# Filler matmuls in attention's first tiles, a reordered routing stage, and one loop for the experts' groups

## The edit

At the start, `ones` is written first, and TensorE issues 7 fillers on it as soon as it is there; in chunk 0, 8 fillers stand behind each tile's `exponents`. In routing, DVE builds 16 blocks of `in_low` instead of 17 and ACT 8 instead of 7; ACT's square root of the norms moves behind these and behind the first split of `w1`. GpSimd issues one indirect load of row 0 (its index tile is zeroed) into the fourth buffer of `xin` as soon as attention's rows are stored, and the counts waited for on that buffer rise by 16. TensorE has 8 fillers instead of 3 ahead of the first gathered tile. The first block of `up` orders its matmuls so that those on `x1_lo` come last, and the group waits only for `x1_hi` and the first `x1_lo` at its start. The loop over groups has 9 passes: pass 0 only transposes the first group's rows and issues fillers, pass i computes group i - 1, and the surplus groups stand inside the body, entered in the last pass alone.

```diff
     EARLY = TILES - B + 1
-    BY_DVE = 17
+    BY_DVE = 16
     assert 2 + C <= FULL
...
     STATES = B + TILES - (B - 1)
-    FOR_PE, FOR_DVE, SETUP = 5, 7, 16
+    FOR_WARMTH, FOR_PE, FOR_DVE, SETUP = 1, 6, 8, 16
 
...
         sp_eng.wait_ge(zero_written, 32)
+        sp_eng.wait_ge(xin_loaded[TB - 1], 32)
         for j in range(1, NT):
-            if j == 2:
-                sp_eng.wait_ge(xin_loaded[TB - 1], 16)
             begin = sp_eng.value_load(tile_begin[0:1, j:j + 1], min_val=0, max_val=TOKENS)
...
 
+        pool.memset(ones[:, :], 1.0).then_inc(const_ready, 1)
         for i in range(2):
...
         pool.memset(tri[:, :], 1.0).then_inc(const_ready, 1)
-        pool.wait_ge(const_ready, 4)
+        pool.wait_ge(const_ready, 5)
         pool.affine_select(out=ident[:, :], in_=ident[:, :], compare_op=ALU.not_equal, fill=1.0, base=0,
...
                            pattern=[[1, P]], channel_multiplier=-1).then_inc(const_ready, 1)
-        pool.memset(ones[:, :], 1.0).then_inc(const_ready, 1)
         for b in range(B):
...
             pool.memset(none[:, :], 0)
+            pool.memset(place_row[:, :], 0)
             pool.memset(every[:, :], 1.0)
...
             pool.wait_ge(x_stored[b], 16 * C + 16)
+        pool.wait_ge(const_ready, SETUP)
+        pool.indirect_dma_start(out=xin[:, TB - 1, :], out_offset=None, in_=xd,
+                                in_offset=bass.IndirectOffsetOnAxis(ap=place_row[:, 0:1], axis=0)).then_inc(xin_loaded[TB - 1], 16)
         pool.wait_ge(token_ready, 1)
...
                     pool.wait_ge(x1T_done, j * TB - TB + t + 1)
-                    if t == TB - 1:
-                        pool.wait_ge(xin_loaded[t], j * 16)
+                if t == TB - 1:
+                    pool.wait_ge(xin_loaded[t], j * 16 + 16)
                 pool.indirect_dma_start(out=xin[:, t, :], out_offset=None, in_=xd,
...
 
-        act.wait_ge(ssq_ready, TILES)
-        act.activation(r["norm"][:, :], ssq_all[:, :], ACT.Sqrt).then_inc(norm_ready, 1)
         act.wait_ge(low_known, 1)
...
         act.activation(in_low[:, BY_DVE:, :], off[:, :, :], ACT.Relu, bias=1.0, scale=-1.0).then_inc(rest_ready, 1)
-        for i in range(PAIRS):
+        w1_high(0, 0)
+        act.wait_ge(ssq_ready, TILES)
+        act.activation(r["norm"][:, :], ssq_all[:, :], ACT.Sqrt).then_inc(norm_ready, 1)
+        for i in range(1, PAIRS):
             w1_high(0, i)
...
     def _(pe):
+        def keep_warm(n, to=5):
+            for _ in range(n):
+                pe.matmul(bank[to][:, 0:P], ones[:, :], ones[:, :], start=True, stop=True)
+
+        pe.wait_ge(const_ready, FOR_WARMTH)
+        keep_warm(7, 7)
         pe.wait_ge(const_ready, FOR_PE)
...
                     exponents(m - 1, (b - 1) % B, early=first and b < 2)
+                    if first:
+                        keep_warm(8, 7)
                 if not (first and b < 2):
...
 
-        def keep_warm(n):
-            for _ in range(n):
-                pe.matmul(bank[5][:, 0:P], ident[:, :], ones[:, :], start=True, stop=True)
-
         chunk(0, first=True)
...
         pe.transpose(bank[6][0:TILES, 0:P], r["token"][:, :], ident[:, :]).then_inc(tokenT_done, 1)
-        keep_warm(3)
+        keep_warm(8)
 
         def transpose_tile(j, t):
-            pe.wait_ge(xin_loaded[t], j * 16 + 16)
+            pe.wait_ge(xin_loaded[t], j * 16 + (32 if t == TB - 1 else 16))
             for k in range(KM):
...
                 cols = slice(P * f, P * f + P)
+                if f == 0:
+                    for w in (w1_hi, w1_lo):
+                        for k in range(KM):
+                            pe.matmul(bank[0][:, 0:n], w[:, k, cols], x1_hi[:, k, 0:n], start=(k == 0 and w is w1_hi), stop=False)
+                    pe.wait_ge(x1l, j * TB + -(-n // P))
+                    for k in range(KM):
+                        last_op = pe.matmul(bank[0][:, 0:n], w1_hi[:, k, cols], x1_lo[:, k, 0:n], start=False, stop=(k == KM - 1))
+                    last_op.then_inc(up_done, 1)
+                    continue
                 for k in range(KM):
...
         def group(j, n, i):
-            pe.wait_ge(x1l, j * TB + -(-n // P))
+            pe.wait_ge(x1l, j * TB + 1)
+            pe.wait_ge(x1h, j * TB + -(-n // P))
             up(j, n)
             if i is not None:
-                wide = pe.value_load(tile_wide[0:1, bass.ds(i + 1, 1)], min_val=0, max_val=1)
+                wide = pe.value_load(tile_wide[0:1, bass.ds(i, 1)], min_val=0, max_val=1)
             pe.wait_ge(y_copied, j * KM + 1)
...
             if i is not None:
-                with pe.If(i < FULL - 1):
+                with pe.If(i < FULL):
                     for t in range(TB - 1):
...
 
-        transpose_tile(0, 0)
-        keep_warm(1)
-        transpose_tile(0, 1)
-        keep_warm(2)
-        pe.wait_ge(groups_ready, 1)
-        more = pe.value_load(tiles_used[0:1, 2:3], min_val=0, max_val=NT - FULL)
-        first_wide = pe.value_load(tile_wide[0:1, 0:1], min_val=0, max_val=1)
-        transpose_tile(0, 2)
-        transpose_fourth(0, first_wide)
-        keep_warm(3)
-        with pe.Fori(0, FULL) as j:
-            chosen = pe.value_load(tile_wide[0:1, bass.ds(j, 1)], min_val=0, max_val=1)
-            with pe.If(chosen < 1):
-                group(j, 3 * P, j)
-            with pe.If(chosen > 0):
-                group(j, TW, j)
-        with pe.If(more > 0):
-            with pe.Fori(0, NT - FULL) as extra:
-                with pe.If(extra < more):
-                    for t in range(TB):
-                        transpose_tile(extra + FULL, t)
-                    group(extra + FULL, TW, None)
-
+        with pe.Fori(0, FULL + 1) as i:
+            with pe.If(i > 0):
+                j = i * (FULL - 1) // FULL
+                chosen = pe.value_load(tile_wide[0:1, bass.ds(j, 1)], min_val=0, max_val=1)
+                with pe.If(chosen < 1):
+                    group(j, 3 * P, i)
+                with pe.If(chosen > 0):
+                    group(j, TW, i)
+                with pe.If(i > FULL - 1):
+                    more = pe.value_load(tiles_used[0:1, 2:3], min_val=0, max_val=NT - FULL)
+                    with pe.If(more > 0):
+                        with pe.Fori(0, NT - FULL) as extra:
+                            with pe.If(extra < more):
+                                for t in range(TB):
+                                    transpose_tile(extra + FULL, t)
+                                group(extra + FULL, TW, None)
+            with pe.If(i < 1):
+                transpose_tile(0, 0)
+                keep_warm(1)
+                transpose_tile(0, 1)
+                keep_warm(2)
+                transpose_tile(0, 2)
+                pe.wait_ge(groups_ready, 1)
+                wide = pe.value_load(tile_wide[0:1, 0:1], min_val=0, max_val=1)
+                transpose_fourth(0, wide)
+                keep_warm(3)
 
...
         link(dve.tensor_scalar(r["start"][:, :], r["start"][:, :], 1.0 / P, -1.0 / P, ALU.mult, ALU.add))
+        dve.wait_ge(xin_loaded[TB - 1], 32)
         dve.scalar_tensor_tensor(out=place_row[:, :], in0=r["low"][:, :], scalar=float(TILES), in1=r["start"][:, :],
```

## The program it belongs to

```python
# attention: q, k, v, f_logit are (4, 8, 768, 48)
f = 1.0 / (1.0 + np.exp(-f_logit))
for t in range(S):
    state = f[:, :, t, :, None] * state + np.einsum('bhd,bhe->bhde', k[:, :, t], v[:, :, t])
    y[:, :, t] = np.einsum('bhd,bhde->bhe', q[:, :, t], state)
x = y.transpose(0, 2, 1, 3).reshape(3072, 384)

# experts: emb (8, 384), w1 (8, 384, 1024), w2 (8, 1024, 384)
xn = x / (np.linalg.norm(x, axis=-1, keepdims=True) + 1e-06)
en = emb / (np.linalg.norm(emb, axis=-1, keepdims=True) + 1e-06)
logits = xn @ en.T / tau
expert_idx = np.argmax(logits, axis=1)
gate_w = softmax(logits)[np.arange(N), expert_idx]
for e in range(E):
    mask = expert_idx == e
    out[mask] = gate_w[mask, None] * (np.maximum(x[mask] @ w1[e], 0.0) @ w2[e])

# feed-forward: w_a, w_b (384, 1536), w_out (1536, 384)
result = ((out @ w_a) * (out @ w_b)) @ w_out
```

## Baseline

| | before |
|---|---|
| median time (lowest to highest of 3) | 802.32 us (802.14 to 802.35) |
| the profiled execution: time, span | 801.86 us, 800.6 us |
| PE busy | 781.9 us, 98% of the span |
| DVE, ACT, POOL busy | 527.2, 379.3, 143.4 us (66%, 47%, 18%) |
| share of the chain that ended last | PE 95%, ACT 2%, DVE 1%, issue 1%, DMA 1% |
| PE busy from 0 to 5, 5 to 10, 10 to 15 and 15 to 20 us | 0.35, 2.07, 4.05, 5.00 us |
| PE busy from 135 to 140, 140 to 145 us | 3.25, 3.92 us |
| granted PE clock from 140 to 145, 145 to 148, 148 to 151, 151 to 154 us | 0.61, 0.50, 0.50, 0.94 |

### Profiler output for the unedited kernel

How to read it: one execution, slowest core, us unless ns; L and a number is a source line. 1 busy time by engine, 2 the same in 40 slices (tenths; PEclk the granted TensorE clock), 3 DMA queues, 4 the chain that set the end, 5 groups by cost and what they waited for, 6 DMA issues and landing times.

```text
span 800.6 us, 14741 instructions
## 1 busy us (share of the span) xinstructions
PE 781.9 (98%) x5244; PEld 709.3 (89%) x5245; DVE 527.2 (66%) x922; ACT 379.3 (47%) x720; POOL 143.4 (18%) x209
## 2 busy tenths in 40 slices
PE   5999999899999999999999999999999999999998
PEld 4899987699999999998888888888888888888898
DVE  6788887757454543647878888666766765676542
ACT  4777774546444454535444445332443443344232
POOL 5544441413324123100000001000200100010021
PEclk9999999799999999999999999999999999999999
DMA  9777761664533442531111111101210210120011
GB/s 217 183 206 199 199 210 53 158 200 168 187 119 117 157 143 93 198 116 31 53 39 41 41 40 61 57 21 40 79 33 27 66 55 20 40 80 20 0 40 40
DMA packets 60094, 77.02 MB, mean 96 GB/s; under 512 B 12785, under 2 KB 49678, under 8 KB 58894
## 3 DMA queue, kind: packets, MB, share of 16 engines
q1 hardware_dynamic: 55694, 65.37, 27.3%
q0 software_dynamic: 4352, 11.04, 4.4%
HBM read 66.92 MB, written 9.48 MB: 95 GB/s over the span
## 4 chain that ended last, share of the span: by engine, by line
PE 95%; ACT 2%; issue 1%; DVE 1%; DMA 1%; POOL 0%; ACTq 0%; DVEq 0%
PE sums L1184 9%; PE high_banks L1184 9%; PE sums L1125 9%; PE low_banks L1114 7%; PE scores L1114 7%; PE scores L1178 6%; PE scores L1177 6%; PE scores L1174 6%; PE low_banks L1174 5%; PE low_banks L1178 5%; PE low_banks L1177 5%; PE high_banks L1125 4%; PE scores L952 4%; PE sums L968 3%; PE high_banks L941 3%; PE sums L959 2%
## 5 line engine op out<-in xcount | busy, mean ns | idle before, releaser
L658 POOL DMA_INDIRECT out<-out_sb,placed x24 | 25.0, 1042 | 444.2 <-ACT out_sb L872 438.3
L861 ACT ACTIVATE part<-scores 128x512 f32<-128x512 f32 x72 | 43.0, 598 | 129.1 <-DVE part L1661 86.0
L1548 DVE TENSOR_TENSOR wab_lo<-wab_raw,wab_hi 128x640 fp32r<-128x640 f32 x72 | 59.0, 820 | 11.9 <-ACT wab_hi L793 11.9
L867 ACT ACTIVATE h_hi<-held 128x512 fp32r<-128x512 f32 x72 | 43.3, 626 | 48.1 <-DVE held L1657 36.3
L1670 DVE TENSOR_TENSOR h_lo<-held,h_hi 128x512 fp32r<-128x512 f32 x72 | 49.1, 685 | 18.6 <-ACT h_hi L867 18.6
L1532 DVE SCALAR_TENSOR_TENSOR h_lo<-low_banks,h_hi 128x432 fp32r<-128x432 f32 x32 | 19.3, 605 | 54.8 <-ACT h_hi L780 54.6
L793 ACT ACTIVATE wab_hi<-wab_raw 128x640 fp32r<-128x640 f32 x72 | 52.6, 732 | 1.9 <-DVE wab_raw L1543 1.9
L1174 PE MATMUL low_banks<-direct_hi,wab_hi 128*128 128x512 f32 x132 | 51.4, 390 | 0.4 <-DVE mixed_lo L1573 0.4
L1178 PE MATMUL low_banks<-direct_hi,wab_lo 128*128 128x512 f32 x132 | 51.7, 391 | 0.0
L1177 PE MATMUL low_banks<-yT_lo,wab_hi 128*128 128x512 f32 x132 | 51.6, 391 | 0.0
L861 ACT ACTIVATE part<-low_banks 128x512 f32<-128x512 f32 x36 | 21.5, 597 | 60.0 <-DVE part L1661 38.3
(11 more groups left out here) (264 smaller groups left out, 2187.7 us busy)
## 6 DMA issues: line engine op xcount, KB each, us to landing
wab_raw<-in_wab SPq DMA_DIRECT2D x36, 384.0 KB, 3.6
w_raw<-in_w SPq DMA_DIRECT2D x8, 1536.0 KB, 6.5
w_raw<-in_w SPq DMA_DIRECT2D x32, 384.0 KB, 4.5
tok<-in_tok SPq DMA_DIRECT2D x48, 192.0 KB, 3.2
qk_all<-in_chan SPq DMA_DIRECT2D x48, 192.0 KB, 3.3
xd<-xst SPq DMA_DIRECT2D x24, 192.0 KB, 1.9
wout_raw<-in_wout SPq DMA_DIRECT2D x1, 1536.0 KB, 6.5
wout_raw<-in_wout SPq DMA_DIRECT2D x1, 768.0 KB, 4.4
```

Of the source, the lines that this page charges most:

```text
L861: act.activation(to[:, :], of[:, :], ACT.Copy).then_inc(kept, 1)
L867: act.activation(h2_hi[h2_at(s)][:, :], held[home[order[s]]][:, :], ACT.Copy).then_inc(h2h, 1)
L1548: dve.tensor_tensor(wab_lo[n % 2][:, blocks, :], wab_raw[n % 2][:, 6 * part:6 * part + 5, :], wab_hi[n % 2][:, blocks, :].bitcast(fp32), A ...
```

## On the chip

The kernel now needs 1.1% more time.

The kernel became slower: 811.25 us (median; 810.97 to 812.24, 4 runs) against 802.34 us (802.14 to 802.44, 4 runs). The ratio is 1.0114, with a 95% interval of 1.0098 to 1.0130. I had forecast 797.8 us.

The account below looks back on a forecast made before the run. The prediction took TensorE to bound the kernel, with 95% of the chain that ended last. Its terms, 2.6 + 0.8 + 0.5 + 0.6 = 4.5 us, gave 797.8 us, range 795.0 to 800.6.

Parts of the forecast that it names:

- the empty pass lies under the wait for the gather: Loop over groups: pass 0 was to be hidden while TensorE waits for gathered rows; no time was charged.
- the passes change nothing afterwards: Loop over groups: after the empty pass, the new loop form was to cost or gain nothing.
- Fillers in attention: Chunk 0: fillers on `ones` were to raise TensorE's speed before the first tile and remove DVE's waits; about 2.6 us.
- three terms: Routing: table load moved 0.8 us, earlier indirect load 0.5 us, more fillers with a start without the last `x1_lo` 0.6 us.
- Moving the table load: Routing: the inverting matmuls' 0.65 us wait for `in_low` was to go; about 0.8 us with the block taken from DVE.
- The early indirect load: Routing: the gather, begun about 1 us after the index is written, was to deliver sooner; 0.5 us less.
- Eight fillers: Before the first gathered tile: five more fillers were to raise the clock; 0.6 us together with starting `up` without the last `x1_lo`.
- The way to a slower time that I named: Chunk 0: low clock, three filler sets each about 2 us too long before `keys`, plus longer loop body; 806 us, slower 0.09.

## Looking back

### Why the prediction was wrong

**The main cause.** The forecast said that the empty pass lies under the wait for the gather and that the passes change nothing afterwards. The first half held as far as the trace shows: ahead of the first group TensorE waited for the gather and not for code. The second half failed, and with it the sign. Behind the first computed group TensorE stood idle for 7.99 us while three packets of its own code came in one after the other, and on the lower clock the next group took 28.54 us instead of 26.28: 10.25 us in all, against a net loss of 9.7 us. Up to 1.3 us of the pause could also have been wait for data, whose last split ended 1.3 us into it. The second cost came with the first: the granted clock was 1.00 before the pause, 0.50 from 182 to 192 us, and 1.00 again in 192 to 194 us.

**Why the code was not there.** Two parts of the change do it, and each was tried.
- The change put 36 more fillers and some other instructions ahead of the loop, and four instructions per short filler moved the loop on by about 145. The kernel before with 35 matmuls put into a branch that is never taken ran 807.94 us against 802.35: nothing more was executed, and the pause (3.42 us, two packets) was there. The changed kernel with the old loop took 806.01 us with a pause of 4.51 us; with the fillers made up to four times as long and correspondingly fewer, 798.95 us and no such pause. So the place of the code is shown to make the pause. Why this place does is argued: by a count of instructions in blocks of 256, the old loop's end moved from block 8 into block 9, where the jump over the wide form, at the end of the first narrow group, then lands. In the changed kernel itself that jump still lands in block 8, and it is the loop's end, behind the surplus groups and the empty pass, that stands in block 10. In all eight kernels the pause goes with the block of the loop's end (none, two and three packets for 8, 9 and 10). But the loop's start went from block 5 to block 6 in every kernel that paused, and no run moved the code on without crossing a border.
- The surplus groups' code, never run with these data, stands in the body, and every pass jumps over it. That adds a third packet: with the old loop plus the surplus groups in its body the kernel took 809.42 us, with them behind it 806.01 us; taken out of the changed kernel's own loop, 807.83 us against 811.25.
- The empty pass did not help. It jumps to the loop's end while TensorE waits for the gather anyway, but the two packets that came in it (145.2 and 148.5 us) spared the first computed pass none: 28 packets came in the whole run against 26. With the check for surplus groups moved so that the empty pass visits it too, the kernel took 812.61 us, and both passes paused. With the empty pass the kernels took 1.8 us more than without it in both pairs tried (811.25 against 809.42, 807.83 against 806.01 us).

From the next pass on no packet is seen, though the wide form is entered for the first time two groups later. The Trainium skill, in "Runtime: NRT & Kernel Launch", section "Instruction fetch mechanics", says that code comes in blocks of 16 KiB (256 instructions), that prefetch is purely sequential, and that a taken branch to a target outside a window of two blocks stalls for a fetch. The trace agrees with the size (0.46 MB in 28 packets) and shows a stall, packets 3.3 and 3.4 us apart. The Trainium skill gives two sizes of the instruction memory in that section, 128 KiB for TensorE (2048 instructions) and only two blocks; here a loop that spans at least four blocks by the count ran its last seven passes without a packet of that queue, so for TensorE the two blocks do not hold.

**Fillers in attention: 2.6 us forecast, 1.6 us gained.** The mechanism was right: 16 score matmuls took 1.16 us already in the first tile, where they had taken 2.08, and VectorE's two waits for them, 1.10 and 1.35 us, went. (The granted clock reads 1.00 there in both kernels, so only the durations show it.) The term was too large because TensorE then met another wait, 1.90 us for the small loads of the embeddings (until 16.92 us), which the slow matmuls had hidden; the granted clock fell to 0.50 from 18 to 20 us behind it, and VectorE's wait for the sums, 1.02 us before, became 2.21 us. With the long fillers the ranking began at 131.76 us, 3.9 us sooner than before, almost without this wait (0.2 us); why those loads landed earlier there is not settled.

**Routing: 1.9 us forecast in three terms, 0.43 us lost.** From the first ranking matmul to the first group's first matmul it took 17.51 us before and 17.94 us after.
- Moving the table load was to bring 0.8 us. ACT came to the squares of `in_low` only at 138.16 us, after 3.81 us of "issue", although their input was ready at 136.34 us. Two packets of the other instruction queue, q14, came between 135 and 136 us; whether ACT waited for its own code was not tried. It went on 4.1 us behind the first ranking matmul (before, with the table load, 3.2 us), and that, with the one square more, ate up what the load's move gave: TensorE still waited 0.68 us for `in_low`, 0.65 us before. VectorE began to write the index 8.2 us behind that matmul in both.
- The early indirect load was to bring 0.5 us. The first gather did begin sooner after its index, 0.28 us instead of 0.97, but its rows then took 5.0 us to the first transpose instead of 3.3. From 140 to 145 us the DMA engines were 0.94 busy after and 0.76 before: the expert's weights, asked for at 138.75 us, were still on their way. That this is what held the gather up was read from the trace, not tried.
- Eight fillers were to raise the clock ahead of the first tile, and the first group was to start without the last `x1_lo`: 0.6 us together. The fillers ended 1.34 us before the tile, the clock stayed at 0.50 from 145 to 151 us, as before, and the first three transposes still took 0.90 us; with the long fillers the clock was 1.00 from 145 us on and they took 0.55 us. Even so 0.54 us came: from the first transpose to the group's first matmul it took 4.25 us instead of 4.79, of which 0.22 us is the wait for `x1_lo` that went. The size was nearly met, but not by the clock.

The way to a slower time that I named, fillers on a low clock holding up the first tiles, did not occur; the longer loop body was mentioned there without a price. Without the code's misplacement the sum was near: the change with the old loop and long fillers took 798.95 us, where I had forecast 797.8. That is partly luck, since two errors offset each other: in its trace attention gained 3.9 us where 2.6 were forecast, and routing 0.9 us where 1.9 were.

### What to carry to other kernels

In a kernel with branches in a loop, the place of the code counts: added instructions, even unused ones, can move a loop to where its first pass has to wait for code (here 5.6 us for 35 matmuls that are never run), with a lower clock behind the pause. That a crossed block border decides it fits all eight kernels but was not tried border by border. After a change to an engine that sets the time, look for idle time that ended on "issue" and for packets of its instruction queue inside it before blaming the logic that was changed. Fill with few long matmuls rather than many short ones (798.95 against 806.01 us), and keep code that is rarely run out of a loop that must jump over it (3.4 us in each of two pairs).

### What was not expected of the hardware

- 35 matmuls that are never executed cost 5.6 us (807.94 against 802.35 us) by their place alone.
- A packet of code was itself on the DMA engines for about 1.1 us (2.6% of 16 engines' 8.2 us for the three of the pause), but packets needed in a row came 3.0 to 3.5 us apart, although the DMA engines were idle for most of that time.
- Code fetched by a jump ahead and back seems to have been fetched again: 28 or 29 packets instead of 26 in the three kernels with an empty pass.
